# The last pair of a seven-product chain: plain block products into four banks, sums taken beside them

**Profiler page.** The page is one execution under the profiler, slowest core; times in us unless marked ns, Lnnn a source line. Parts: engine busy times, 40 slices in busy tenths (PEclk is TensorE's granted clock), DMA queues, the critical chain, the costliest instruction groups (busy, mean ns, idle before and its releaser), DMA issues.

```text
span 566.9 us, 11999 instructions
## 1 busy us (share of the span) xinstructions
PE 554.6 (98%) x4478; PEld 434.7 (77%) x4478; DVE 437.6 (77%) x745; ACT 298.5 (53%) x572; POOL 236.2 (42%) x216
## 2 busy tenths in 40 slices
PE   9999999999999999999999999999999999999994
PEld 5899987666666656666566668888888888888883
DVE  2447789799775788788776989999897898775656
ACT  1345667555864426553446565656645465554542
POOL 2657982286520045424585535254223352230103
PEclk9999999999999999999999999999999999999998
DMA  7999892000054539986476460325933548316101
GB/s 236 349 370 368 312 337 86 2 20 1 19 93 169 194 104 232 269 224 222 122 223 159 102 208 28 131 77 159 168 120 87 184 114 213 131 66 205 66 2 74
DMA packets 83562, 88.52 MB, mean 156 GB/s; under 512 B 39978, under 2 KB 65714, under 8 KB 82868
## 3 DMA queue, kind: packets, MB, share of 16 engines
q1 hardware_dynamic: 81156, 83.00, 49.3%
q10 hardware_dynamic: 1872, 3.21, 1.5%
q0 software_dynamic: 480, 1.57, 0.9%
HBM read 64.96 MB, written 13.64 MB: 139 GB/s over the span
## 4 chain that ended last, share of the span: by engine, by line
PE 83%; DVE 11%; issue 2%; DMA 1%; ACT 1%; DVEq 0%; SPq 0%; POOL 0%; ACTq 0%; POOLq 0%
PE bank L806 34%; PE bank L909 19%; PE bank L827 16%; PE bank L605 3%; PE bank L575 2%; PE bank L616 2%; PE bank L682 2%; DMA arena<-w 1%; PE bank L626 1%; DVE arena L1691 1%; DVE arena L1622 1%; PE bank L588 1%; DVE arena L1437 1%; PE bank L750 1%; DVE arena L1517 1%
## 5 line engine op out<-in xcount | busy, mean ns | idle before, releaser
L806 PE MATMUL bank<-arena 128*128 128x256 f16 x2016 | 255.7, 273 | 1.6 <-DVE arena L1745 0.6
L806 PEld LDWEIGHTS bank<-arena 128*128 128x128 f16 x2016 | 196.0, 98 | 52.4 <-DVE arena L1745 1.6
L827 PE MATMUL bank<-arena 128*128 128x512 f16 x576 | 144.0, 379 | 0.1
L909 PE MATMUL bank<-arena 128*128 128x256 f16 x1008 | 125.1, 273 | 0.0
L909 PEld LDWEIGHTS bank<-arena 128*128 128x128 f16 x1008 | 98.5, 98 | 11.7 <-issue 0.3
L827 PEld LDWEIGHTS bank<-arena 128*128 128x128 f16 x576 | 56.1, 98 | 43.3 <-issue 0.4
L2197 POOL TENSOR_TENSOR arena<-arena 128x256 f32<-128x256 f32 x24 | 21.5, 897 | 143.3 <-DVE arena L1847 138.0
L1823 DVE TENSOR_TENSOR arena<-arena 128x512 f16<-128x512 f32 (+1 forms) x72 | 56.5, 837 | 18.3 <-ACT arena L1251 18.3
L1174 ACT ACTIVATE arena<-arena 128x512 f16<-128x512 f32 x48 | 30.2, 629 | 46.4 <-DVE arena L1745 43.7
L1251 ACT ACTIVATE arena<-arena 128x512 f16<-128x512 f32 (+1 forms) x96 | 51.1, 571 | 2.5 <-DVE arena L1838 1.9
L1691 DVE SCALAR_TENSOR_TENSOR arena<-arena 128x512 f16<-128x512 f32 x48 | 35.7, 744 | 14.4 <-ACT arena L1174 14.4
(11 more groups left out here) (145 smaller groups left out, 810.9 us busy)
## 6 DMA issues: line engine op xcount, KB each, us to landing
arena<-fold_dram SPq DMA_DIRECT2D x24, 896.0 KB, 4.7
arena<-w SPq DMA_DIRECT2D x48, 256.0 KB, 5.8
arena<-w SPq DMA_DIRECT2D x24, 512.0 KB, 6.7
arena<-attn SPq DMA_DIRECT2D x15, 512.0 KB, 6.1
fold_dram<-arena SPq DMA_DIRECT2D x8, 896.0 KB, 4.9
arena<-attn SPq DMA_DIRECT2D x4, 1024.0 KB, 9.1
out<-arena SPq DMA_DIRECT2D x12, 256.0 KB, 6.0
x_near<-arena ACTq DMA_DIRECT2D x6, 256.0 KB, 6.1
```

The source lines that it names most:

```text
L806: last = nc.tensor.matmul(bank_, wst[:, i, wx, w, kt, :], xs[s % 2][:, x, ux, :, kt, :], start=not started and k == 0, stop=k == 5, skip_g ...
L827: last = nc.tensor.matmul(ops[t][:], hT[n % 2][:, half, hx, t * P:(t + 1) * P], wdn[:, i, wx, half * DM:(half + 1) * DM], start=first and ...
L909: last = nc.tensor.matmul(acc[q][:, HT * t:HT * t + HT], block_[:, P * t:P * t + P], wd2[:, m % 4, wx, SHARE_W[q], :], start=i == 0 and t ...
```

**Timings so far.**

| | before |
|---|---|
| time, median of 3 runs | 566.08 us (566.04 to 568.81) |
| the profiled execution's own time | 568.72 us |
| its span | 566.9 us |
| TensorE (PE) busy | 554.6 us, 98% |
| VectorE (DVE) busy | 437.6 us, 77% |
| ScalarE (ACT) busy | 298.5 us, 53% |
| GpSimd (POOL) busy | 236.2 us, 42% |
| share of the chain that ended last: PE, DVE, DMA | 83%, 11%, 1% |

**Reference program.**

```python
def _moe2_ref(x, g_ln, w_ch1, w_ch2):
    mu = np.mean(x, axis=-1, keepdims=True)
    var = np.mean((x - mu) ** 2, axis=-1, keepdims=True)
    xn = (x - mu) / np.sqrt(var + 1e-06) * g_ln
    ch = np.maximum(xn @ w_ch1, 0.0) @ w_ch2      # 512 -> 2048 -> 512
    return (x + ch).astype(np.float32)

def reference(**kwargs):
    ...
    attn_out = _attn_ref(**attn_kwargs)
    B, H, S, D = attn_out.shape                   # 2, 8, 768, 64
    x = np.ascontiguousarray(attn_out.transpose(0, 2, 1, 3)).reshape(B, S, H * D)
    x = _moe_ref(x=x, **moe_kwargs)
    return _moe2_ref(x=x, **moe2_kwargs)
```

**Modification.** The last pair (`LAST`) no longer takes part in the seven products. Its hidden blocks are multiplied with four plain blocks of the down weights, eight block products in place of seven, into banks Q2, Q3, Q4 and Q5, each of which then also carries one quarter's own sum (`corner_product`). One weight block that the seven products don't hold as such is loaded and split three pairs earlier (`load_corner`, `corner16`). The sums of Q1, Q6 and Q7 are taken once the pair before the last has been added, and Q5's share of quarter (1, 1) is taken before its bank receives quarter (0, 1). Three of the last pair's four VectorE block sums, its GpSimd sum and two of its four operand splits are left out. The upper two tiles are stored as quarters' columns instead of rows.

```diff
@@ -91,6 +91,8 @@
 PLAIN_RUNS = (0, 5, 10, 15, 19, 24)
+LAST = PAIR * STAGES - 1
+CORNER_PAIR = LAST - 3
 
@@ -223,6 +225,7 @@
         sum1 = [part((24 + 4 * c) * KB, SLOT) for c in range(6)] + raw4
+        corner, corner16 = part(138 * KB, HT), part16(139 * KB, 2, HT)
 
@@ -484,6 +487,11 @@
 
+            def load_corner():
+
+                sp.wait_ge(round_done, 4 * PAIR * (STAGES - 1 - GROUPS))
+                sp.dma_start(corner, w2_view[1][SLOTS - 1][:, 1, HT:]).then_inc(w4_in[0], 16)
+
             def load_fold(m):
@@ -495,19 +503,20 @@
 
-                last = s == STAGES - 1
                 if tiles[0] == 0:
-                    if last:
-                        sp.wait_ge(qv_out, 6 * (s - GROUPS) + 6)
-                    else:
-                        sp.wait_ge(up_res, 4 * (s - GROUPS + 1))
+                    sp.wait_ge(up_res, 4 * (s - GROUPS + 1))
                 else:
-                    sp.wait_ge(qv_out, 6 * (s - GROUPS + 1) + (1 if last else 0))
-                    if last:
-                        sp.wait_ge(up_res, 4 * (s - GROUPS) + 3)
+                    sp.wait_ge(qv_out, 6 * (s - GROUPS + 1) + (1 if s == STAGES - 1 else 0))
                 for t in tiles:
                     t += NT * (s - GROUPS)
                     sp.dma_start(out[t], U[:, t, :]).then_inc(y_out, 16)
+
+            def send_columns(s, j):
+
+                sp.wait_ge(qv_out, 6 * (s - GROUPS) + 8 + j)
+                t = NT * (s - GROUPS)
+                sp.dma_start(out[t:t + 2, :, HT * j:HT * j + HT].rearrange("t p n -> p t n"),
+                             quarter(s, 0, j)).then_inc(y_out, 16)
 
@@ -553,11 +562,14 @@
                     flip(s + 1, k)
+                if n == CORNER_PAIR - 1:
+                    load_corner()
                 if i == 3 and s > GROUPS:
                     send_rows(s - 1, (2, 3))
                     send_rows(s - 1, (0, 1))
-            send_rows(STAGES - 1, (0, 1))
             send_rows(STAGES - 1, (2, 3))
+            send_columns(STAGES - 1, 0)
+            send_columns(STAGES - 1, 1)
             sp.wait_ge(y_out, 16 * TILES)
@@ -908,8 +920,31 @@
                                         wd2[:, m % 4, wx, SHARE_W[q], :], start=i == 0 and t == 0 and k == 0,
-                                        stop=i == PAIR - 1 and k == 2, skip_group_check=True)
+                                        stop=(i == PAIR - 1 or n == LAST - 1) and k == 2, skip_group_check=True)
                 if t == 1 and k == 2:
+                    last.then_inc(share_done, 1)
+
+            def corner_product(i, j, half, t):
+
+                m = LAST - SEVEN
+                if (i, j) == (0, 1) and half == 0 and t == 0:
+                    pe.wait_ge(qv_out, 6 * (STAGES - 1 - GROUPS) + 1)
+                zz_half = half == i
+                if t == 0:
+                    pe.wait_ge(bl_done, 4 * m + (1 if zz_half else 2))
+                    if half == 1 and j == 1:
+                        pe.wait_ge(wl_done[3], SLOTS + 1)
+                hidden = h_zz if zz_half else h_s13
+                lane = HT * (1 - i if zz_half else half) + P * t
+                q = ((Q4, Q5), (Q2, Q3))[i][j]
+                for k, (hx, wx) in enumerate(((0, 0), (0, 1), (1, 0))):
+                    if half == 0:
+                        w = wd2[:, m % 4, wx, (B21W, B22W)[j], :]
+                    else:
+                        w = wd2[:, m % 4, wx, B11W, :] if j == 0 else corner16[:, wx, :]
+                    last = nc.tensor.matmul(acc[q][:, HT * t:HT * t + HT], hidden[:, hx, lane:lane + P], w, start=False,
+                                            stop=not zz_half and k == 2, skip_group_check=True)
+                if not zz_half and t == 1:
                     last.then_inc(share_done, 1)
@@ -971,10 +1006,11 @@
                 for k in range(6):
-                    share(PAIR * STAGES - 2, q, k)
-            for q in (Q4, Q1, Q5, Q7, Q6, Q2, Q3):
-                for k in range(6):
-                    share(PAIR * STAGES - 1, q, k)
+                    share(LAST - 1, q, k)
+            pe.wait_ge(fold_in[(LAST - SEVEN) % 4], 32 + 16 * ((LAST - SEVEN) // 4 + 1))
+            for i, j, half in ((1, 0, 1), (1, 1, 1), (0, 0, 0), (1, 0, 0), (1, 1, 0), (0, 0, 1), (0, 1, 0), (0, 1, 1)):
+                for t in range(2):
+                    corner_product(i, j, half, t)
 
@@ -1241,19 +1277,22 @@
                 m = n - SEVEN
-                act.wait_ge((s_done, s_done, s_done, zq_done)[g], (4 * m + 1, 4 * m + 3, 4 * m + 4, 3 * m + 3)[g])
+                if n == LAST and g == 1:
+                    act.wait_ge(copy_out, 5 * m + 5)
+                else:
+                    act.wait_ge((s_done, s_done, s_done, zq_done)[g], (4 * m + 1, 4 * m + 3, 4 * m + 4, 3 * m + 3)[g])
                 if m == 0:
                     act.wait_ge((g2_done, g2_done, o_done, o_done)[g],
                                 (((PAIR - 1) * GROUPS,) * 2 + (NT * (GROUPS - 1) + 1, NT * GROUPS))[g])
                 else:
                     act.wait_ge(share_done, 7 * m + (-5, -3, -2, 0)[g])
-                hi, frm = ((h_zz, zz), (h_s13, s13), (h_s2, s2), (h_zs4, zs4))[g]
+                hi, frm = ((h_zz, zz), (h_s13, zs4 if n == LAST else s13), (h_s2, s2), (h_zs4, zs4))[g]
                 nc.scalar.activation(hi[:, 0, :], frm, ACT.Relu if g == 0 else ACT.Copy).then_inc(bh_done, 1)
 
             def first_sum(s):
 
                 act.wait_ge(osc_done, 2)
-                act.wait_ge(share_done, 7 * PAIR * (s - GROUPS + 1) - 5)
+                act.wait_ge(share_done, 7 * PAIR * (s - GROUPS + 1) - (12 if s == STAGES - 1 else 5))
                 act.wait_ge(flip_done[2], 16 * 2 * min(s + 1, STAGES - 1))
@@ -1292,7 +1331,16 @@
                 act.wait_ge(zq_done, 3 * m + 1)
-                nc.scalar.activation(c2[:, 0:HT], c2[:, 0:HT], ACT.Relu).then_inc(copy_out, 1)
+                if n == LAST:
+                    act.wait_ge(bl_done, 4 * m)
+                nc.scalar.activation(zs4[:, HT:TOK] if n == LAST else c2[:, 0:HT], c2[:, 0:HT],
+                                     ACT.Relu).then_inc(copy_out, 1)
+                if n == LAST:
+                    first_sum(s)
+                    block_hi(n, 0)
+                if n == CORNER_PAIR:
+                    act.wait_ge(w4_in[0], 16 + 16 * SLOTS // 2 + 16)
+                    nc.scalar.activation(corner16[:, 0, :], corner, ACT.Copy, scale=wscale[:, 3:4]).then_inc(wh_done[3], 1)
                 for c in W3_CHUNK.get(n, ()):
@@ -1306,16 +1354,8 @@
                 nc.scalar.activation(zs4[:, 0:HT], both[:, 0:HT], ACT.Relu, scale=H_SCALE2).then_inc(copy_out, 1)
-                block_hi(n, 0)
-
-            def last_rows(n):
-
-                block_hi(n, 1)
-                block_hi(n, 2)
-                block_hi(n, 3)
-                first_sum(STAGES - 1)
-                act.wait_ge(share_done, 7 * PAIR * GROUPS - 1)
-                nc.scalar.activation(c2, acc[Q2][:], ACT.Copy, scale=osc[:, 1:2]).then_inc(qa_out, 1)
+                if n < LAST:
+                    block_hi(n, 0)
 
@@ -1363,7 +1403,7 @@
                 pair_of_seven(n)
-            last_rows(PAIR * STAGES - 1)
+            block_hi(LAST, 1)
 
@@ -1815,7 +1855,7 @@
                 dve.wait_ge(bh_done, 4 * m + g + 1)
-                to, frm = ((h_zz, zz), (h_s13, s13), (h_s2, s2), (h_zs4, zs4))[g]
+                to, frm = ((h_zz, zz), (h_s13, zs4 if n == LAST else s13), (h_s2, s2), (h_zs4, zs4))[g]
                 if g == 0:
@@ -1836,6 +1876,8 @@
                 nc.vector.tensor_tensor(tiles2(zz), tiles2(zz), other, ALU.add).then_inc(s_done, 1)
+                if n == LAST:
+                    return
                 dve.wait_ge(s_done, 4 * m + 1)
@@ -1846,23 +1888,29 @@
 
+            def counted(s, q):
+
+                return 7 * (PAIR * (s - GROUPS + 1) - (2 if s == STAGES - 1 else 1)) + q + 1
+
             def add_product(s, q, quarters):
 
-                dve.wait_ge(share_done, 7 * (PAIR * (s - GROUPS + 1) - 1) + q + 1)
+                dve.wait_ge(share_done, counted(s, q))
                 for i, j in quarters:
                     u = quarter(s, i, j)
                     last = nc.vector.scalar_tensor_tensor(u, tiles2(acc[q][:]), osc[:, 1:2], u, ALU.mult, ALU.add)
                 last.then_inc(qv_out, 1)
 
-            def middle_sums(s):
-
-                done = 4 * (s - GROUPS)
-                dve.wait_ge(share_done, 7 * (PAIR * (s - GROUPS + 1) - 1) + Q6 + 1)
+            def sixth_sum(s):
+
+                dve.wait_ge(share_done, counted(s, Q6))
                 dve.wait_ge(qa_out, s - GROUPS + 1)
                 dve.wait_ge(flip_done[3], 16 * min(s + 1, STAGES - 1))
                 nc.vector.scalar_tensor_tensor(w_sum, acc[Q6][:], osc[:, 1:2], v_sum, ALU.mult, ALU.add).then_inc(qv_out, 1)
-                dve.wait_ge(qv_out, 6 * (s - GROUPS) + 3)
-                dve.wait_ge(up_res, done + 1)
+
+            def seventh_sum(s):
+
```

(50 more changed lines are left out.)

**Effect.** Faster: a run takes 0.53% less time than it did.

The changed kernel takes 563.86 us against 566.5 us, medians of 20 runs each. The ratio is 0.9947, with a 95% interval of 0.9931 to 0.9962, so it is 2.2 to 3.9 us faster. The span of the profiled execution is 563.5 us, where it was 566.9.

A forecast was written before the change was run, and what follows sets the result against it. TensorE bounds the kernel up to the last pair's rounds, then a tail. VectorE ending 2.3 us earlier and 0.9 us from the store, together 3.2 us, gave 562.8 us, 8 times in 10 between 561.6 and 564.4.

The forecast's parts named there:

- account of the stores: Behind the last add: two stores leave near 558.9, one near 560, only one of 256 KB follows; end 2.9 us after it.
- over 0.5%: Whole kernel: a time below 563.25 us, given a chance of 0.66; within 0.5% 0.31, slower 0.03.
- TensorE's part: Closing down products: 42 matmuls become 48, six more at 0.11 us each, ending at about 560.0 with no gap.
- VectorE's part: Tail sums: two sums and two adds run about 554 to 557.5 under the matmuls; VectorE ends at 560.8, 2.3 us earlier.
- the 0.9 us: Saving in the store after the last add: the end comes 2.9 us after it instead of 3.84 us.
- The prepared weight block: Weight block loaded and split three pairs earlier: falls into idle time of ScalarE and VectorE.
- The strongest way to the other side: VectorE delivers the second low half some 2 us late and column stores are slow; time stays at about 565.8 us.

**Why the prediction was right, and where its account of the stores was not.**

**The main cause.** The change takes the combining of Q1, Q6 and Q7 off the path behind the last products: their banks are complete one pair earlier, so VectorE forms their sums while TensorE multiplies. This lets the stores begin earlier: the first one waited for the two adds of the combined sum before, and waits for the second of the four quarters' adds now. From the start of the last pair's closing up products to the first store it took 10.82 us before and 7.28 us after. These 3.54 us, less 0.19 us by which the new form of the stores takes longer from the first issue to the end (4.67 us against 4.48), are the 3.35 us between the spans (15.30 and 11.95 us from that point). The timed ratio of 0.9947 (0.9931 to 0.9962) says the same, 2.2 to 3.9 us. With the plain block products kept and only the sums moved behind them, the kernel was as slow as before: ratio 0.9997 (0.9977 to 1.0017).

**The number.** The forecast took 3.2 us off 566.08 us, a median of three runs, and so named 562.8. With 20 runs of each the kernel before stood at 566.5 us and the changed one at 563.86, and 3.2 us lies within the measured 2.2 to 3.9. That the gain is over 0.5% was shown only narrowly: it is 0.53%, with an interval of 0.38% to 0.69%, so on which side of that line it fell is in part luck.

**TensorE's part was right.** The forecast was that six more matmuls put its end at about 560.0, with no gap; it ended at 559.79. Counted from the start of the last pair's closing up products, the end moved by 0.49 us (7.75 to 8.24) instead of 0.66, as the old kernel had lost about 0.2 us, probably waiting for the first low half: with VectorE's work made lighter there, its 62 closing matmuls took 6.93 us instead of 7.09. The 48 new products took 5.40 us in one piece.

**VectorE's part was right.** The forecast end was 560.8; it was 560.58. The sums and the two adds were expected at about 554 to 557.5 under the matmuls and ran from 553.86 to 557.48. The order is tight: the last add waited only 0.37 us for TensorE. Leaving one of the eight block products out took 0.66 us from TensorE, and 0.48 us from the end of the last add.

**It was not by itself that VectorE had less to do.** VectorE's busy time from 540 us on fell by 2.4 us, and its end came 2.5 us earlier from the start of the span, which looks like a cause. Taking about 2 us of block sums and low halves from the kernel before moved its last add by 0.16 us: VectorE then waited for bank Q5. In the kernel before, the chain of waits ran through TensorE until that bank was full and only then through VectorE:

```profile
552.42 4.32 PE bank L909 x38
...
557.44 0.74 DVE arena L1854
558.18 0.67 DVE arena L1863
...
558.87 0.76 DVE arena L1866
...
560.23 2.17 DVEq L106
562.40 0.66 DVE arena L1854
```

(The chain of the kernel before: start us, us, what. L1854 are adds of a bank to a quarter, L1863 and L1866 the sixth and seventh sums; DVEq L106 is the end of VectorE's program, which already waits behind the two adds of the combined sum.) Only work behind 556.7 counted, and the change moved that work. In the changed kernel it is different: VectorE was busy for 7.59 of the 7.67 us from 551.79 to 559.46, a stretch that holds the first three of the four quarters' adds, and the first issue stayed at 7.27 us when TensorE had one product less. There the three block sums left out, some 0.4 us each, would most likely have delayed the first store. No run put them back, so their share of the gain is open.

**Nor was it the order of the products.** With seven products kept and those for the combined sums multiplied first, the last add ended only 0.42 us earlier and the time stood, ratio 1.0002 (0.9981 to 1.0024). The sixth sum started only 5.17 us after the closing up products began, after a wait for its bank, against 2.31 us in the changed kernel.

**A good part of what was removed was a clash, not arithmetic.** The two adds of the combined sum took 2.74 us while GpSimd added, and 1.29 us when GpSimd's last adds were cut to 8 columns; the last add then ended 1.44 us earlier. That would be 1.4 of the 3.5 us by which the first store came forward, by the trace; the timed runs of that kernel alone (0.9982, 0.9962 to 1.0002) do not set it apart from nothing. The forecast counted the 2.74 us as they stood and named GpSimd beside them. The Trainium skill, page "SBUF — State Buffer", section "SBUF: two separate sides", says that VectorE and GpSimd hold a shared pair of ports in turn, each for a whole instruction, and that this concerns VectorE operations with two SBUF inputs, beside those in a two-port mode. The rows agree: the adds with both inputs in SBUF went from 2.74 to 1.29 us, while a sum with one input in a PSUM bank took 0.75 us beside a GpSimd add as well as alone.

**The account of the stores gave the right sum by the wrong rule.** The forecast was that the end follows the last add, and comes 2.9 us after it instead of 3.84 because only one store is left behind it; it came 2.92 us after it. But the end did not hang on the last add. The four stores are one stream that keeps the transfer engines busy from 0.7 us after the first issue on. In the changed kernel, by the windows of its trace (stretch, then busy time of the engines, granted clock, share of transfers, GB/s):

```profile
558.83:559.50 0.67, 0.67 (x8) 0.60 (x7) 0.63 (x1) 0.00 (x0) 0.00 (x0) 1.00 0.00 0
559.50:560.00 0.50, 0.29 (x3) 0.01 (x1) 0.17 (x1) 0.00 (x0) 0.00 (x0) 1.00 0.63 238
560.00:560.50 0.50, 0.00 (x0) 0.00 (x0) 0.50 (x1) 0.00 (x0) 0.00 (x0) 1.00 1.03 373
...
562.00:562.50 0.50, 0.00 (x0) 0.00 (x0) 0.00 (x0) 0.00 (x0) 0.00 (x0) 0.97 1.01 358
562.50:563.00 0.50, 0.00 (x0) 0.00 (x0) 0.00 (x0) 0.00 (x0) 0.00 (x0) 0.50 0.23 76
```

Their share is full from 560.0 to 562.5, across the last add at 559.83 to 560.58. Two runs took the rules apart. With all stores issued behind an unmoved last add, the span ended 1.78 us later, as much as the first issue was delayed, where 0.9 had been expected. With one product left out, the last add ended 0.48 us earlier, the first issue stayed, and the span end moved by 0.04 us. In the eight kernels profiled the span ended 4.48 to 4.67 us after the first store's issue, while the time behind the last add went from 2.92 to 4.70. The agreement of the 0.9 us was luck: by the rule that these runs bear out, the 3.35 us are 3.54 for the first issue less 0.19 for slower stores. The first issue was no term of the forecast's sum.

**The prepared weight block cost nothing that shows.** It was forecast to fall into idle time. Its two splits took 0.50 us on ScalarE and 0.48 us on VectorE, and TensorE was busy without a gap from 500 us to the last pair's closing up products (51.55 of 51.55 us).

**The strongest way to the other side did not occur.** It was a second low half some 2 us late. That half was done at 555.20 and was first used at about 556.4 by the forecast; the 48 products show no gap.

**What to carry to other kernels.**

A last step that spends more products can be faster, if it leaves other accumulators complete while it multiplies and their combining fits under it; count only work behind the point where the chain leaves the bound engine. Where the outputs leave in a stream that fills the transfer engines, as four stores of 256 KB issued within 1.8 us did here, the end is set by when the first of them can be issued, so bring one output tile to its end early rather than shorten the last add. Before restructuring a tail, look for two engines adding in it at the same time: here that was worth about 1.4 us by the trace.

**What the runs showed of the hardware that was not expected.**

- 1 MB of stores filled all transfer engines (share 1.0, about 380 GB/s in whole rows), so that the span ended 4.48 to 4.51 us after the first issue. With half of the bytes as 1 KB pieces instead of 2 KB it was 4.64 to 4.67 us: 4.67 both with the last issue 1.78 us behind the first and with it 1.34 us behind.
- Two float32 adds of 128x512 on VectorE took 2.74 us beside GpSimd adds and 1.29 us without them.
